# Attention, two channel-mixing blocks: earlier key and query loads, and the splits ahead of the first quad in another order

### What does this kernel compute?

```python
# attention: a window of 16 keys either side, and 24 summary keys (max over 32 rows)
k_sum = k.reshape(B, H, nb, 32, D).max(axis=3)
v_sum = v.reshape(B, H, nb, 32, D).mean(axis=3)
a = softmax([scale*q@k^T where |i-j|<16, scale*q@k_sum^T + log(32)])
x = a @ concat(v, v_sum)                      # (2, 768, 512)
# mixer: tokens, then channels
u = x + (relu(x^T @ w_tok1) @ w_tok2)^T       # w_tok1 768x256, w_tok2 256x768
x = u + relu(u @ w_ch1) @ w_ch2               # w_ch1 512x1536, w_ch2 1536x512
# second mixer
xk, xr = mu*x + (1-mu)*x_prev                 # x_prev: x one row later
out = sigmoid(xr @ w_r) * (relu(xk @ w_k)**2 @ w_v)
```

### Which lines change?

SyncE loads the keys and queries of pair 2 before round 0 and then, in round p, those of pair p + 3, into the buffers of pair p + 1 once TensorE has turned them; they stay ahead of v8 and vw in the queue. The rounds of SyncE are written out instead of looped. ScalarE and VectorE split h1 of batch 1 (high_h1, low_h1 of tiles 2 and 3) further forward among the splits of u. GpSimd begins the split of w2(0) after the second product of quad 0 instead of after eight token tiles; that of w2(1) has the same condition as before (16 token tiles), written another way.

```diff
@@ sync @@
             sp.wait_ge(tree_step, 1)
             load_v8(1)
+            sp.wait_ge(k_turned, 2)
+            sp.wait_ge(q_turned, 2)
+            load_qk(2, 0)
 
             def pair(p, par, i=None):
                 sp.wait_ge(qbank_read, 5 * p + 5)
                 spread_vs(par)
+                if p + 3 < NP:
+                    sp.wait_ge(k_turned, 2 * p + 4)
+                    sp.wait_ge(q_turned, 2 * p + 4)
+                    load_qk(p + 3, 1 - par)
                 if i is not None:
-                    sp.wait_ge(q_turned, 2 * p + 2)
-                    sp.wait_ge(k_turned, 2 * p + 2)
-                    load_qk(p + 2, par)
                     sp.wait_ge(tree_step, 2 * p + 3)
                     load_v8(p + 2)
                 sp.wait_ge(av_done, 3 * p + 1)
@@
-            with sp.Fori(0, NP // 2 - 1) as i:
-                for par in range(2):
-                    pair(2 * i + par, par, i)
+            for p in range(NP - 2):
+                pair(p, p % 2, p // 2)
             pair(NP - 2, 0)
@@ gpsimd @@
-                if q < 2:
-                    pool.wait_ge(tok2_done, 2 * KT * (q + 1))
+                if q == 0:
+                    pool.wait_ge(prod_done, P6)
+                elif q == 1:
+                    pool.wait_ge(tok2_done, NGR * KT)
                 wait_second(pool, q - 2)
                 split_w2(q)
@@ scalar @@
             high_u(0, 3)
             high_u(0, 4)
+            high_h1(2)
             high_u(0, 5)
-            high_h1(2)
             high_u(0, 6)
+            high_h1(3)
             high_u(0, 2)
-            high_h1(3)
@@ vector @@
             low_u(0, 3)
+            low_h1(2)
             low_u(0, 4)
             low_u(0, 5)
-            low_h1(2)
+            low_h1(3)
             low_u(0, 6)
             low_u(0, 2)
-            low_h1(3)
```

### What does the profiler show before the change?

How to read it: one execution, slowest core, us unless ns; L and a number is a source line. 1 busy time by engine, 2 the same in 40 slices (tenths; PEclk the granted TensorE clock), 3 DMA queues, 4 the chain that set the end, 5 groups by cost and what they waited for, 6 DMA issues and landing times.

```text
span 494.8 us, 8248 instructions
## 1 busy us (share of the span) xinstructions
PE 470.8 (95%) x2896; PEld 423.8 (86%) x2896; DVE 294.4 (59%) x672; ACT 225.3 (46%) x475; POOL 140.3 (28%) x147
## 2 busy tenths in 40 slices
PE   4888889997999999999999999999999999999996
PEld 4777778786999999999998998999889889989985
DVE  5588877479476656655646776576726246454521
ACT  3799887554233334232222342436535335344411
POOL 6354554164053356533526346000000000000000
PEclk9999999999899999999999999999999999999999
DMA  9999995302012121221203223230010010001001
GB/s 203 184 200 213 243 214 125 112 9 77 1 43 86 45 85 57 71 86 42 86 1 127 85 87 129 87 126 0 1 64 0 0 43 21 0 0 64 0 0 64
DMA packets 53465, 38.11 MB, mean 77 GB/s; under 512 B 21440, under 2 KB 45760, under 8 KB 53440
## 3 DMA queue, kind: packets, MB, share of 16 engines
q1 hardware_dynamic: 53440, 37.78, 30.1%
HBM read 33.43 MB, written 3.15 MB: 74 GB/s over the span
## 4 chain that ended last, share of the span: by engine, by line
PE 75%; SPq 6%; DVE 5%; issue 4%; DMA 4%; ACT 2%; POOL 2%; ACTq 0%; POOLq 0%; DVEq 0%
PE bank L1212 18%; PE bank L1214 18%; PE bank L1213 18%; PE bank L1345 12%; PE bank L1346 6%; DMA kn<-in_k_dram 3%; SPq L367 2%; SPq L376 2%; DVE w1L L962 1%; DVE ucL L970 1%; DMA v<-in_v_dram 1%; PE bank L1264 1%; DVE rL L1063 1%; SPq L387 1%; PE bank L1194 1%
## 5 line engine op out<-in xcount | busy, mean ns | idle before, releaser
L1212 PE MATMUL bank<-ucH,w1H 128*128 128x384 f32 x168 | 57.1, 340 | 0.6 <-DVE c L1058 0.4
L1214 PE MATMUL bank<-ucH,w1L 128*128 128x384 f32 x168 | 56.7, 337 | 0.0
L1213 PE MATMUL bank<-ucL,w1H 128*128 128x384 f32 x168 | 56.6, 337 | 0.0
L740 ACT ACTIVATE rH<-c 128x384 fp32r<-128x384 f32 x36 | 18.9, 526 | 69.3 <-DVE c L1058 69.3
L1214 PE MATMUL bank<-xkH,WkL 128*128 128x384 f32 x128 | 43.1, 336 | 0.0
L1212 PE MATMUL bank<-xkH,WkH 128*128 128x384 f32 x128 | 43.0, 336 | 0.0
L1213 PE MATMUL bank<-xkL,WkH 128*128 128x384 f32 x128 | 42.9, 335 | 0.0
L570 POOL TENSOR_TENSOR w2L<-stg,w2H 128x512 fp32r<-128x512 f32 x24 | 38.9, 1640 | 1.0
L1214 PE MATMUL bank<-WvH,k2L 128*128 128x512 f32 x96 | 37.8, 394 | 0.0
L1213 PE MATMUL bank<-WvL,k2H 128*128 128x512 f32 x96 | 37.8, 394 | 0.0
L1134 DVE SCALAR_TENSOR_TENSOR k<-bank,kr 128x384 f32<-128x384 f32 x32 | 17.8, 555 | 33.4 <-ACT kr L790 33.4
(11 more groups left out here) (141 smaller groups left out, 1202.3 us busy)
## 6 DMA issues: line engine op xcount, KB each, us to landing
stg<-in_moe_w_ch_dram SPq DMA_DIRECT2D x24, 512.0 KB, 3.4
vw<-in_v_dram SPq DMA_DIRECT2D x16, 240.0 KB, 4.6
kn<-in_k_dram SPq DMA_DIRECT2D x16, 192.0 KB, 3.8
qn<-in_q_dram SPq DMA_DIRECT2D x16, 192.0 KB, 4.1
v<-in_v_dram SPq DMA_DIRECT2D x16, 192.0 KB, 4.6
out_dram<-o_sb SPq DMA_DIRECT2D x12, 256.0 KB, 2.0
stg<-in_moe_w_k_dram SPq DMA_DIRECT2D x4, 512.0 KB, 3.5
stg<-in_moe_w_v_dram SPq DMA_DIRECT2D x4, 512.0 KB, 4.2
```

The source lines that it names most:

```text
L740: act.activation(rH[slot][:, f, half * GR:half * GR + GR], src, ACT.Relu).then_inc(rh_done, 1)
L1212: pe.matmul(dst, wH, mH, start=start, stop=False, **more)
L1213: pe.matmul(dst, wH, mL, start=False, stop=False, **more)
L1214: return pe.matmul(dst, wL, mH, start=False, stop=stop, **more)
```

### What were the times without the change?

| | us |
|---|---|
| median of 3 runs (lowest to highest) | 496.17 (495.71 to 496.63) |
| the profiled execution's own time | 496.88 |
| its span in the trace | 494.8 |
| PE busy | 470.8 (95%) |
| DVE busy | 294.4 (59%) |
| ACT busy | 225.3 (46%) |
| POOL busy | 140.3 (28%) |

### Did it help?

About level: a run takes 0.49% less time than it did.

The kernel with the change took 493.41 us (median of 17 runs, 491.12 to 495.11), the kernel before in the same sets of runs 495.43 us (494.04 to 498.41). The ratio is 0.9951, 95% interval 0.9937 to 0.9966: faster by 0.5%, about 2.4 us, where 488.2 us were forecast. The profiled execution after has a span of 491.5 us (before 494.8) and took 493.55 us.

A forecast was written before the change was run, and what follows sets the result against it. The prediction took TensorE, busy 471 of 495 us, to bound the kernel. It summed 4.5 us at the first quad and 3.5 us in the attention to 8.0 us, so 488.2 us, between 484.5 and 492.5.

The forecast's parts named there:

- The quad: At the first quad, TensorE's 3.02 us wait for the last h1L and the low clock after it go: 4.5 us off.
- the low clock behind it: Right after the h1L wait TensorE's clock is 0.52 for 3.5 us, costing another 1.7 us, taken to go with the wait.
- VectorE's earlier subtractions: Before the last h1L, moving the split of w2 lets these run undisturbed, giving the third microsecond of the wait.
- The attention: TensorE's five waits for keys, 5.4 us, go with a round more of lead; 3.5 us saved counted for all of this.
- ScalarE's spare time: ScalarE is busy 11.07 of 12 us in an attention round, so about 0.9 us, some 3.7 us over four stretches, can return.
- the summary rows as a possible next wait: In the attention, values or summary rows, still behind keys in the queue, may become the next wait; no size given.
- the 0.86 at 72 to 84 us: TensorE, busy throughout there, runs at clock 0.86, a loss of 1.7 us that a denser attention may or may not keep.
- The strongest other side: Full queue delays value windows: 9 us of waits replace 5.4, clock falls again, quad's gain lost, about 497.5 us; slower: 0.04.

### Why was the prediction right at the quad and wrong in the attention?

**The main cause of the outcome.** The kernel became about 2 us faster (493.41 beside 495.43 us) because the change won 4.5 us at the first quad and lost 1 to 2.5 us in the attention, where the earlier keys held up the rows v8, from which the summary values come. With only the splits changed (the order of those of u and h1, and the later start of w2's) the kernel took 490.89 us beside 495.06; with SyncE's loads changed alone it took 497.09. With both, and the rows v8 put back ahead of the early keys, it took 490.79.

**The quad, forecast 4.5 us, measured 4.5 us: right.** The reasoning was that TensorE's wait of 3.0 us for the last h1L (the low part of the token product h1) would go, and with it the low clock behind it. In the traces the stretch from the transposes of the first token tile in the quad, token(8), to those of the next shrank from 7.22 to 2.73 us, and the granted clock, 0.52 of full speed for 3.5 us before, was 1.00. So a wait of 3.0 us had cost half as much again through the clock. Two ucL of 0.95 us each now stand behind the h1L. The rest came from VectorE's earlier subtractions. Before, while GpSimd split w2, they ran like this:

```profile
113.05 3.86 POOL L570 TENSOR_TENSOR w2L<-stg,w2H 128x512 fp32r<-128x512 f32 x2
114.28 1.47 DVE L986 TENSOR_TENSOR ucT<-u,ucT 128x768 f32<-128x768 f32 x1
115.68 2.05 DVE L986 TENSOR_TENSOR ucT<-u 128x768 f32<-128x768 f32 x1
```

With the split put off, the same two took 0.96 and 0.95 us. That is 1.6 us; 0.65 of it went into a new wait of VectorE for h1H. These shares are read from the traces; the order and the later split of w2 were not run apart. The Trainium skill, page "SBUF — State Buffer", section "Who interferes with whom", says that a VectorE instruction with two inputs in SBUF contends with a GpSimd instruction that reads SBUF, and one with at most one SBUF input outside the two-port modes does not. The trace agrees: the subtractions of two SBUF tiles went from 0.95 to 1.47 and 2.05 us, while the additions that read PSUM (u<-bank,u) stayed at 0.54 to 0.55 us under the same split.

**The attention, forecast 3.5 us saved, measured a loss of 1 to 2.5 us: wrong, and this is the step that failed.** TensorE waited 5.4 us for keys, and a round more of lead did remove those waits, but 9.7 us of waits for the summary values stood in their place (0.3 us before). The step from there to 3.5 us saved took ScalarE's spare time, 0.9 of 12 us, as the limit, and put the next wait at nothing. The limit was the load queue. A round of the attention moves about 2.1 MB (six transfers of 192 KB, two of 240, four of 20, the token weights' 256 and the broadcast's 146), and over six rounds the queue moved 211 GB/s before the change (14.4 to 75.0 us) and 210 GB/s after it (15.8 to 75.3 us). Measured from broadcast to broadcast a round took 10.1 us before and 10.3 after. The waits for keys were the place where this pace showed, not its cause. Four runs bear this out. With v8 issued ahead of the early keys the waits for the summary values fell from 9.7 to 0.8 us, but others took their place, and the token stage began at 98.71 us, no earlier than the 98.76 us with the keys where they had been. With most of the value windows left out of the queue, 22% of the bytes, the round fell to 8.9 us with the early keys and 9.3 without, and the token stage began at 95.80 and 93.64 us instead of 100.27 and 99.78. As the bytes left out came in packets under 512 bytes, it stays open whether bytes or packets fill the queue.

**Where the loss came from.** The forecast named the summary rows as a possible next wait but gave it no price. In program order the loads of pair 3's keys, not needed for a round, and a wait for the turns of pair 1's queries, went in front of the rows v8 of pair 2. Those rows were issued at 21.02 instead of 18.11 us, GpSimd could sum them only at 26.51 instead of 23.60, and TensorE waited 1.68 us at 29.71. Putting v8 first removes the loss: 490.79 us instead of 493.41 (ratios to the kernel before 0.9904 and 0.9951), with everything else the same. With the bytes cut the order with early keys is 2.2 us behind the old one in every round from the third on, so the delay is not made up there.

The size of the loss stays open. By where the token stage begins it is 0.5 us with SyncE's part alone and 1.1 us with both parts, against the kernel before, and 1.6 us against the kernel with v8 first. By the medians it is 2.0 us for SyncE's part alone, with an interval that reaches zero, and 2.5 to 2.6 us for both parts against the kernels that have only the splits changed or v8 first. Writing the loop out, which is a part of the change, measured nothing clear on its own: 495.86 us beside 495.06, a ratio of 1.0008 (0.9979 to 1.0038), and in its trace the token stage began 0.6 us late. The loss that v8 in front gives back is not the loop's, as both of those kernels have it written out.

**The clock in the attention.** The forecast left open whether the 0.86 at 72 to 84 us would go. It did, but 0.86 stood at 12 to 24 us instead, and with the SyncE part alone it stood in three stretches of 12 us. No gain came of it. Part of the loss may be clock. The mean granted clock of a launch had its median at 0.993 with both parts, at 0.998 with the splits changed alone and at 0.999 with v8 first; the differences of 0.005 and 0.006 of 491 us are 2.5 and 2.9 us, an estimate and an upper bound, since TensorE was not busy all the time. It is at most a part: the five launches with both parts that had a clock of 0.996 or more still took 491.12 to 493.71 us, 492.6 on average.

**The strongest other side.** It had value windows come late in every round and the whole end at 497.5 us. The mechanism was of the right kind, a full queue that turns one wait into another, but the rows v8 were what came late, and the loss of 1 to 2.5 us was not enough to undo the quad. Its terms, 3.6 us more of waiting and 1.7 us for the clock against 4.5 us won, come to about 497 us and not 497.5. The range should have reached further towards it: a DMA share of 90% or more in each of the first six slices of the page before was the sign that an order of loads could at best move the wait. The Trainium skill, page "DMA: Bandwidth & Descriptors", section "Specifications", gives 512 bytes as the least transfer for full rate; by that figure a queue could be full at a low rate. Here 21,440 of 53,465 packets are under that size and the attention's rate was 211 GB/s, but no run here changed the packet size alone.

### What carries over to other kernels?

A wait for one load in a stage whose queue is nearly full tells where the pace shows, not what it is: before an earlier issue is credited, divide the bytes of a round by the rate the trace shows and compare that with the round's length. When a prefetch is pulled forward in an in-order queue, look at what now stands behind it, the prefetch's own semaphore wait included, and put whatever is needed first in front. A wait on the matmul engine late in a dense stretch is worth more than its length when the rows behind it show a low clock, and moving two independent vector operations behind the urgent one is a cheap way to be rid of it.

### What did the runs show of the hardware?

Where VectorE and GpSimd overlapped, both took longer: beside VectorE's subtractions of SBUF tiles, which took 1.47 and 2.05 us instead of 0.95, GpSimd's two halves of w2L took 3.86 us, and in the new place

```profile
125.87 2.54 POOL L573 TENSOR_TENSOR w2L<-stg,w2H 128x512 fp32r<-128x512 f32 x2
```

2.54 us. I had not expected, either, that the attention could be 5.5 to 6 us shorter with a fifth of its load bytes left out and the keys in their old place (token stage from 93.64 us instead of 99.17, or 99.78 with the loop written out): of all that was tried, this was the largest lever.
